# VectorE makes a turned pair's residue ahead of its transposes, in a fused attention and gated-convolution kernel

**Trace summary.** How to read it: one execution, slowest core, us unless ns; L and a number is a source line. 1 busy time by engine, 2 the same in 40 slices (tenths; PEclk the granted TensorE clock), 3 DMA queues, 4 the chain that set the end, 5 groups by cost and what they waited for, 6 DMA issues and landing times.

```text
span 1513.5 us, 35661 instructions
## 1 busy us (share of the span) xinstructions
PE 1506.1 (100%) x14588; PEld 1387.6 (92%) x14588; DVE 1251.9 (83%) x1700; ACT 1069.8 (71%) x1739; POOL 5.0 (0%) x14
## 2 busy tenths in 40 slices
PE   9999999999999999999999999999999999999999
PEld 7778899999899889999999988999999998999998
DVE  8898787778988878687898987868789888777877
ACT  8776665678967666666896766666789676666667
POOL 0000000000000000000000000000000000000000
PEclk9999999999999999999999999999999999999999
DMA  6744443344544434335364443434436345353421
GB/s 204 210 109 119 115 131 114 98 143 127 160 121 111 116 103 134 115 102 154 118 168 114 109 114 107 121 115 119 141 114 177 106 109 142 89 139 101 123 89 44
DMA packets 266114, 187.02 MB, mean 124 GB/s; under 512 B 119008, under 2 KB 229088, under 8 KB 265952
## 3 DMA queue, kind: packets, MB, share of 16 engines
q1 hardware_dynamic: 265952, 184.75, 43.2%
HBM read 105.00 MB, written 79.70 MB: 122 GB/s over the span
## 4 chain that ended last, share of the span: by engine, by line
PE 97%; DVE 2%; ACT 1%; issue 0%; ACTq 0%; DVEq 0%
PE ps_av L722 53%; PE ps_h L752 17%; PE ps_y L778 17%; PE ps_s L638 7%; PE ps_y L722 1%; ACT attn L911 0%; PE ps_y L752 0%; PE ps_y L647 0%; PE ps_y L821 0%; PE ps_s L821 0%; DVE attn L1140 0%; PE ps_s L679 0%; PE ps_s L676 0%; PE ps_s L671 0%; DVE attn L1223 0%
## 5 line engine op out<-in xcount | busy, mean ns | idle before, releaser
L1187 DVE TENSOR_TENSOR attn_lo<-attn,attn_hi 128x1024 fp32r<-128x1024 f32 (+4 forms) x363 | 376.4, 1037 | 183.2 <-ACT attn_hi L926 181.9
L722 PE MATMUL ps_av<-attn_hi,v_hi 64*128 64x512 f32 (+2 forms) x2646 | 433.7, 360 | 1.7 <-DVE u_sb L1207 1.5
L722 PE MATMUL ps_av<-attn_hi,v_lo 64*128 64x512 f32 (+2 forms) x2646 | 432.4, 360 | 0.0
L722 PE MATMUL ps_av<-attn_lo,v_hi 64*128 64x512 f32 (+2 forms) x2646 | 431.7, 360 | 0.0
L911 ACT ACTIVATE attn<-ps_s 128x512 f32<-128x512 f32 (+2 forms) x322 | 170.7, 584 | 248.1 <-PE ps_s L638 246.6
L722 PEld LDWEIGHTS ps_av<-attn_hi,v_hi 64*128 64x128 f32 x2646 | 303.2, 185 | 23.4 <-issue 2.3
L722 PEld LDWEIGHTS ps_av<-attn_hi,v_lo 64*128 64x128 f32 x2646 | 298.2, 185 | 18.7
L722 PEld LDWEIGHTS ps_av<-attn_lo,v_hi 64*128 64x128 f32 x2646 | 296.5, 184 | 20.4 <-DVE attn_lo L1187 1.6
L926 ACT ACTIVATE attn_hi<-attn 128x1024 fp32r<-128x1024 f32 (+2 forms) x224 | 192.2, 859 | 14.6 <-PE ps_av L722 11.5
L778 PE MATMUL ps_y<-g_hi,w_hi 64*128 64x512 f32 (+2 forms) x832 | 187.4, 367 | 0.0
L778 PE MATMUL ps_y<-g_hi,w_lo 64*128 64x512 f32 (+2 forms) x832 | 187.3, 366 | 0.0
(11 more groups left out here) (143 smaller groups left out, 1916.4 us busy)
## 6 DMA issues: line engine op xcount, KB each, us to landing
mirrored<-mirror SPq DMA_DIRECT2D x160, 256.0 KB, 4.2
attn<-mirrored SPq DMA_DIRECT2D x80, 512.0 KB, 4.0
mirrored<-mirror SPq DMA_DIRECT2D x160, 128.0 KB, 2.3
attn<-mirrored SPq DMA_DIRECT2D x40, 320.0 KB, 3.1
attn<-mirrored SPq DMA_DIRECT2D x44, 256.0 KB, 2.9
u_sb<-u_win SPq DMA_DIRECT2D x20, 512.0 KB, 4.5
out<-y_sb SPq DMA_DIRECT2D x20, 512.0 KB, 4.7
raw<-v_all SPq DMA_DIRECT2D x36, 256.0 KB, 3.6
```

What stands on the lines that cost most here:

```text
L722: done = mm(av_bank(n)[:, c, 0:WIDTHS[n]], v[rows, j * MODEL + c * P:j * MODEL + (c + 1) * P], a[rows, 2 * part_slot(n, p) + e, 0:WIDTHS[n ...
L1187: dve.tensor_tensor(attn_lo[:, at:at + k, cols], attn[:, slot(n, p), 0:k, cols], attn_hi[:, at:at + k, cols].bitcast(F32), ALU.subtract).t ...
```

**Old kernel.**

| | before |
|---|---|
| time, median of 3 runs | 1513.98 us (1513.84 to 1516.03) |
| the profiled execution's own time | 1515.26 us |
| its span | 1513.5 us, granted clock 1.00 |
| TensorE (PE) busy | 1506.1 us (100%) |
| VectorE (DVE) busy | 1251.9 us (83%) |
| ScalarE (ACT) busy | 1069.8 us (71%) |
| mean DMA rate | 124 GB/s |

**Task.**

```python
# u, v: (4, 3136, 256); z: (4, 3136, 64); d_ff = 1024, 3 taps; all float32
scores = matmul(z, z.T) / 3136                 # symmetric for each batch
attn = maximum(scores, 0.0) ** 2               # symmetric too
x = u * matmul(attn, v)
h = maximum(x @ w_in, 0.0)
conv = sum_k conv_w[k] * pad(h)[k:k + S]       # depthwise along the sequence, 3 taps
y = (h * sigmoid(conv)) @ w_out
```

**Change tried.** For a turned pair VectorE now makes the residue (split_attn) first and the transposes (turn_attn) second. The residue no longer stands behind the transposes; the transposes now stand behind the residue's wait for attn_hi. As the transposes are now the last reader of a turned pair's slot, what refills a slot (ScalarE's relu_scores, and SyncE's load_mirror) waits for mirror_ready, which the transposes count up, where the slot's pair was turned, and for attn_split as before where it wasn't.

```diff
+        def slot_free(n, p):
+
+            before = STEPS[n * PAIRS + p - SLOTS]
+            if turned(*before):
+                return mirror_ready, turned_through(*before)
+            return attn_split, n * PAIRS + p - SLOTS + 1
...
                         for h, stores in stored_through(g):
                             sp.wait_ge(mirror_stored[h], stores)
-                sp.wait_ge(attn_split, n * PAIRS + p - SLOTS + 1)
+                sp.wait_ge(*slot_free(n, p))
...
                     if n * PAIRS + p >= SLOTS:
-                        act.wait_ge(attn_split, pair_before(n, p, SLOTS) + 1)
+                        act.wait_ge(*slot_free(n, p))
...
                     if p == LAST - 1 and n > 0:
                         gate_by_u(n)
+                    split_attn(*splitting)
                     if turned(*splitting):
                         turn_attn(*splitting)
-                    split_attn(*splitting)
...
             split_piece(0, 4)
+            split_attn(0, 2)
             turn_attn(0, 2)
-            split_attn(0, 2)
```

**Outcome.** About level: a run takes 0.17% more time than it did.

| | before | changed |
|---|---|---|
| time, median of 20 runs | 1514.16 us (1513.84 to 1516.03) | 1516.24 us (1515.94 to 1520.19) |
| ratio | | 1.0017, 95% interval 1.0011 to 1.0024 |
| the profiled execution's own time, its span | 1515.26, 1513.5 us | 1518.44, 1516.6 us |
| VectorE busy | 1251.9 us | 1261.1 us |

The change makes the kernel slower by 2.1 us. The profiled execution of the changed kernel lies 2.2 us above its own median: in each trace some blocks run about 1 us long without anything that the order explains (two of the first batch in the changed kernel, one of the second batch in the kernel before), so what follows compares block by block and not span by span.

A forecast was written before the change was run, and what follows sets the result against it. The prediction took TensorE to bound the kernel. Its terms, -0.8 us at the start and 0 after it, summed to -0.8 us, or 1513.2 us, with a range of 1511.0 to 1515.5 us.

The forecast's parts named there:

- TensorE bounds the kernel and is idle only near the start: TensorE busy all 62 us of the second batch's block 0, idle 2.54 and 1.52 us in the first two stretches.
- 0.8 us is gained at the start: Start-up: residue ahead of two transposes lets TensorE's matmuls start at about 30.8 us, not 31.98; 0.8 of 1.2 us gained.
- VectorE, where ScalarE rounds the pair, would idle some 1.6 us where it idled 0.28 us: Pairs ScalarE rounds: VectorE idles some 1.6 us, transposes and convolution come 1.3 us later; eight pairs ask about 10 us.
- this delay is made up: After the start: VectorE makes up the later transposes and convolution, with 5 us idle in a stretch; 0 us change.
- The other way out that was named: Block 0 of three batches: VectorE some 2 us behind, gate and residue late; about 6 us, 1520 us; slower 0.09.

**Why the prediction was wrong.**

The kernel became slower by 2.1 us, 0.17% (1516.24 against 1514.16 us). The main cause: in the first block of batches two, three and four, the two transposes of a pair used to fill VectorE's last wait for ScalarE's attn_hi and now stand behind it. The wait ends at the same point of the block as before, 41.83 us in, but 1.12 us more work follows it, so VectorE comes 1.12 us later to the gate by u, its product with u at the block's end for which TensorE's next block waits, and it had only 0.62 us to give. So each of these blocks grows from 54.13 to 54.63 us, 1.5 us in all. With the residue first only for pairs that VectorE casts, these blocks took 54.11 to 54.13 us; with it first only for pairs that ScalarE rounds, 54.61 to 54.62 us.

- That TensorE bounds the kernel and is idle only near the start, 2.54 and 1.52 us in the first two stretches: right in the main. All of the loss is TensorE held up at a block's end. But nearly all of the 1.52 us is one wait of 1.51 us for VectorE's gate at the end of the second block: VectorE already bounded that place, so any work added to it there shows in the time. And that TensorE was busy in all of 62 us was taken for safety. A busy row says that TensorE doesn't wait, not by how much it doesn't. The distance was in the trace of the kernel before, at the one instruction where VectorE waited for TensorE: 0.62 us ahead of the gate.
- That 0.8 us is gained at the start, of the 1.2 us by which the residue comes sooner: the gain was there in place and did not last. TensorE's matmuls on that residue came 0.97 us sooner, but at the block's end TensorE waited 0.77 us for one of VectorE's casts, and 0.20 us was left at the first gate, no more than the 0.24 us by which that profile ran ahead before the changed order set in. The term counted the wait that goes and not the next one for VectorE behind it. How much is left on average stays open: kernels that are the same up to that gate differ in it by 0.66 us in the old order (56.43 and 57.09 us) and by 0.41 us in the new one (56.23 and 55.82 us), and the two kernels with the new order for a part of the pairs had it at 57.53 and 55.76 us.
- That VectorE, where ScalarE rounds the pair, would idle some 1.6 us where it idled 0.28 us, and push the convolution 1.3 us later: the mechanism was right, and the delay too, as the convolution at that place came 1.23 us later (44.20 in place of 42.97 us into the block). The idle time was 0.53 us, since VectorE came to that place later already. Over the block it idled 0.76 us more, not the 10 us that eight such pairs would ask for: in most of them it came to the residue after ScalarE had finished.
- That this delay is made up, so that 0 us is lost after the start: this is the step that failed; in place of 0 the blocks after the first lost 2.3 us. The prediction set the demand against 5 us of idle time in a stretch of 62 us. Nearly all of that idle time is waiting for ScalarE and comes before the last stretch of the block, where VectorE runs without a gap. It does make up what is lost ahead of the last wait; what is moved behind that wait can only be paid from the 0.62 us at the gate. Cutting about 0.7 us of VectorE's work behind the last such wait gave 54.13 us back in the changed kernel, and adding 1.44 us there to the kernel before gave 54.9 us.
- The other way out that was named (VectorE can't make it up and is late, 2 us in each of three blocks, 1520 us) had the mechanism and the three places, and four times the size (0.50 us in each was measured).
- Missed altogether: a residue right behind the cast that it reads costs about 0.15 us more per pair (3.09 against 2.93 us for cast, residue and two transposes). Here too only the pairs behind the last wait count. In the second block of the first batch, where TensorE was waiting 1.51 us for VectorE's gate already, four of eight such pairs stand there and cost 0.49 us; in the second block of the second batch one does and costs 0.12 us, and batches three and four lose 0.11 and 0.10 us. With the new order only for ScalarE's pairs these blocks took 53.66 and 59.05 us, against 53.65 and 59.1 us before: there the cast pairs are the whole loss, 0.8 us in all. That VectorE runs without a wait to the end of these stretches leaves nothing for slots or stores to delay there.

That slots come free later and stores start later played no part that was seen in the first block of batches two to four: ScalarE's last attn_hi comes 41.83 us into the block in both kernels, and with slots and stores still hanging on the transposes, less work for VectorE brought the old length back.

**What to carry to other kernels.**

Before an order is changed on an engine that is off the critical path, look in each stage for two instructions: the last one at which that engine waits for a third engine, and the one at which it meets the bound engine. What it loses ahead of the first is taken out of that wait, as long as the wait lasts. What is added or moved behind the first can only be paid from its lead over the bound engine at the second, here 0.62 us, and not from its idle time in all. Work that needs only an early input is best placed ahead of a wait for a late one, since it fills the wait. And an instruction that reads what its own engine has just written is better off with an independent one between them.

**What the runs showed of the hardware.**

On VectorE an instruction that waits for the one in front of it starts later. The residue of 128x512 started 0.72 us after the last where each repeat was followed by a wait for it (1.44 us for two), and what came behind the third, unwaited for, started 0.61 us after it; the residue of 128x1024 started 0.73 us behind the cast that it reads, the transposes 0.60 us behind the same kind of cast. A residue of 128x1024 also started 0.60 us behind a residue of 128x512 that it doesn't read (388.73 and 388.13 us in the changed kernel), so it isn't the kind of instruction. The Trainium skill (VectorE: DVE Perf Modes, The DRAIN you can't avoid) reports a chain of eight copies that took the same time with a semaphore after each as with one at the end; it doesn't say whether those copies waited for each other. Here a wait on the last instruction costs 0.11 to 0.13 us, and the measurement decides.
